# Local attention in bands of 32 queries, and the product of two weight matrices in half blocks between the pairs of heads

## The chip, the cores and the metric

One core of a Trainium2 chip runs the whole program. It has five engines that work at their own pace and meet at semaphores: TensorE (PE in the profile, its weight loads PEld), VectorE (DVE), ScalarE (ACT), GpSimd (POOL) and SyncE (SP, which here issues the loads and stores). Sixteen DMA engines move data between the memory outside (HBM) and the on-chip buffers. The metric is the device time of one execution in microseconds. Three runs of the kernel before took 763.36 us (median), 761.33 and 768.32.

## The reference

Everything is float32. For 4 batches of 8 heads, 576 positions and 64 columns per head, two attentions are added: one over means of 4 positions (144 of them), repeated to 576, and a local one in which a query sees the keys at a distance of at most 3.

```
pos = np.arange(S)
mask = np.abs(pos[:, None] - pos[None, :]) < factor          # factor = 4
scores = np.where(mask, scale * np.matmul(q, k.transpose(0, 1, 3, 2)), -1000000000.0)
...
x = (out_up + out_local).transpose(0, 2, 1, 3).reshape(B * S, H * D)   # 2304 x 512
h = (x @ w1) * (x @ w2) @ w3                                           # 512 -> 1024 -> 1024
x = h @ w_out                                                          # 1024 -> 512
```

After that a router picks one of 8 experts for each of the 2304 tokens; each expert is two matrix products with a ReLU between them (512 to 1024 to 512), scaled by the router's weight.

## The kernel before

The program has four stages in a row. **The fold** computes w3 x w_out (1024 x 1024 times 1024 x 512), so that the gated product needs one matrix less later. **The attention** goes through 16 pairs of heads (4 batches x 4). **The chunks** take 384 tokens at a time through w1, w2 and the folded matrix, with the router beside it. **The experts** come last. Only the first two stages, and the splitting of w1 and w2 that runs beside them, are touched.

Float32 products with a large contraction are made of three faster products: each matrix is split into a high part and a low part (high by a ScalarE copy into a rounded format, low by a subtraction), and PARTS lists the three products, high x high, high x low and low x high.

The fold has 8 row blocks of 128; block `f` takes 24 matmuls with 512 columns (`fold`, L640 to L648). The kernel before makes six blocks ahead of the attention and the last two between the scores of the first two pairs. Each block needs 512 KB of w3 (`load_w3`), split by ACT (`w3_hi`) and DVE (`w3_lo`), and all of w_out, 2 MB in 8 pieces (`wo_raw`). Its result is taken out of PSUM by ACT and DVE (`fold_hi`, `fold_lo`).

For a pair of heads the local attention is cut into 9 windows of 64 queries and 70 keys (`QW`, `KW`). TensorE makes the scores of the means and of the windows (`scores_means`, `scores_local`); DVE adds a mask of 0 and -1e9 (`band`), takes maxima, sums and divides (`max_means`, `max_local`, `norm`); ACT takes the exponentials (`exp_means`, `exp_local`, the latter window by window with the maximum as bias); TensorE transposes the probabilities (`transposes`, four groups), ACT copies them out of PSUM (`copy_transposes`), TensorE multiplies by the values (`values_local`, `values_means`), and DVE adds the two outputs into `x_t` (`combine`). The loops are software pipelined: while pair i is multiplied by its values, the scores of pair i+2 are made. POOL makes the means of q, k and v (`means_qk`, `means_v`) and, once per pair, the low part of a piece of w1 or w2 of 128 x 512 (`piece_lo`), whose high part is ACT's (`piece_hi`).

SP issues in program order; a wait for a buffer holds everything behind it. Per pair it loads q and k (`qk_b`, 128 rows of 4656 bytes), v for the means (`v_b`, in the code `v4_b`, 72 rows), v in windows (`vw_b`, 70 rows, each of 9 runs of 512 bytes) and a piece of w1 or w2 (`w_raw`, 128 rows of 2 KB). All of them are double buffered.

Of the kernel before, what the change touches and what calls it, by code (L numbers as in the profile page):

```python
# [23 lines left out]
F32 = mybir.dt.float32  # L24
# [3 lines left out]
ALU = mybir.AluOpType  # L28
# [33 lines left out]
def attention_moe_kernel(nc, qk, v, w1, w2, w3t, wo, wg_rows, wgt, ew1, ew2, out):  # L62
# [17 lines left out]
    KW = QW + 2 * PAD  # L80
# [7 lines left out]
    PIECE = 2 * KD * F // NT  # L88
# [4 lines left out]
    NW_O = KF  # L93
    WO_K = KF // NW_O
# [17 lines left out]
    wo_s = at("wo_s", [P, 2, KF, D], F32R, R)  # L112
    w3_s = [at(f"w3_s{b}", [P, 2, KF, P], F32R, R + 32768 + 8192 * b) for b in range(2)]
# [6 lines left out]
    vw_b = [at(f"vw_b{b}", [KW, NW, D2], F32, AT + 9344 + 4608 * b) for b in range(2)]  # L120
    v4_b = [at(f"v4_b{b}", [HD, 2, FACTOR, D2], F32, AT + 18560 + 4096 * b) for b in range(2)]
    ptl = at("ptl", [KW, NW, P], F32, AT + 26752)
    ptd = at("ptd", [HD, 2 * ND, P], F32, AT + 31360)

    x_t = at("x_t", [P, KD, N], F32, FO)
    wo_raw = at("wo_raw", [P, KF, D], F32, FO)
    w3_raw = [at(f"w3_raw{b}", [P, KF, P], F32, FO + 16384 + 4096 * b) for b in range(2)]
    e1_raw = at("e1_raw", [P, KD, FF], F32, FO)
    e2_raw = at("e2_raw", [P, KFF, D], F32, FO + 16384)

    qkm = [at(f"qkm{b}", [P, 2, QDP], F32, TMP + 1280 * b) for b in range(2)]
# [82 lines left out]
    with ExitStack() as ctx:  # L214
        def sem(name):
# [4 lines left out]
        SL_A = (NW + 1) // 2  # L220
        HALVES = ((0, SL_A), (SL_A, NW))
# [5 lines left out]
        O_D = NW * QW - 512  # L227
# [20 lines left out]
        s_masked, s_lmax, s_dmax, s_dmax0 = sem("s_masked"), sem("s_lmax"), sem("s_dmax"), sem("s_dmax0")  # L248
        s_lexp, s_dexp = sem("s_lexp"), sem("s_dexp")
# [67 lines left out]
        def _(sp):  # L317
            def load_w3(f, b):
                sp.dma_start(w3_raw[b][:], w3t[:, bass.ds(f * P, P)].rearrange("(k p) f -> p k f", p=P)
                             ).then_inc(s_w3[b], 16)  # L320
# [15 lines left out]
            load_w3(0, 0)  # L336
            for i in range(NW_O):
                sp.dma_start(wo_raw[:, WO_K * i:WO_K * (i + 1)],
                             wo.rearrange("(k p) n -> p k n", p=P)[:, WO_K * i:WO_K * (i + 1)]).then_inc(s_wo[i], 16)
            load_w3(1, 1)  # L340
            for b in range(2):
                sp.wait_ge(s_w3lo, b + 1)
                load_w3(2 + b, b)
            for i in range(2):
                load_qk(i, i)
                load_v4(i, i)
                load_vw(i, i)
            with sp.Fori(2, KF // 2) as j:
                for b in range(2):
                    sp.wait_ge(s_w3lo, 2 * j + b - 1)  # L350
                    load_w3(2 * j + b, b)


            sp.dma_start(w_raw[0][:], w1[0:P, 0:PIECE]).then_inc(s_wraw[0], 16)
            sp.dma_start(w_raw[1][:], w1[0:P, PIECE:2 * PIECE]).then_inc(s_wraw[1], 16)
# [8 lines left out]
            def later(j, w, row, last=False):  # L364
                for b in range(2):
                    i = 2 * j + b
                    sp.wait_ge(s_vm, i)
                    settled(sp)
                    load_v4(i, b)
                    if not last:  # L370
                        next_qk(i + 2, b)
                    sp.wait_ge(s_pvl, i - 1)
                    settled(sp)
                    load_vw(i, b)
                    sp.wait_ge(s_wlo, i - 1)
                    sp.dma_start(w_raw[b][:], w[bass.ds(row, P), b * PIECE:(b + 1) * PIECE]).then_inc(s_wraw[b], 16)

            for b in range(2):
                next_qk(2 + b, b)
            with sp.Fori(1, KD) as j:  # L380
                later(j, w1, j * P)
            with sp.Fori(KD, 2 * KD - 1) as j:
                later(j, w2, j * P - D)
            later(2 * KD - 1, w2, D - P, last=True)
# [75 lines left out]
        def _(po):  # L460
# [37 lines left out]

            def piece_lo(i, b):
                po.wait_ge(s_whi, i + 1)  # L500
                cols = bass.ds(i * PIECE, PIECE)
                nc.gpsimd.tensor_tensor(w_s[:, LO, cols], w_raw[b][:], w_s[:, HI, cols].bitcast(F32), ALU.subtract
                                        ).then_inc(s_wlo, 1)

# [4 lines left out]
            means_qk(0, 0, 0)  # L509
            means_qk(1, 1, 0)  # L510
            chain.leave(1)
            with po.Fori(0, PAIRS // 2 - 1) as j:
                chain.enter(j, 4)
                for b in range(2):
                    means_v(2 * j + b, b, j)
                    means_qk(2 * j + b + 2, b, j + 1)
                    piece_lo(2 * j + b, b)
                chain.leave(PAIRS // 2 - 1)
            for b in range(2):
                means_v(PAIRS - 2 + b, b, PAIRS // 2 - 1)  # L520
                piece_lo(PAIRS - 2 + b, b)
# [116 lines left out]
        def _(pe):  # L638

            def fold(f, b, first=False):  # L640
                pe.wait_ge(s_w3lo, f + 1)
                pe.wait_ge(s_foldfree, f + 1)
                for k in range(KF):
                    if first and k % WO_K == 0:
                        pe.wait_ge(s_wolo, k // WO_K + 1)
                    for n, (s, r) in enumerate(PARTS):
                        mm = nc.tensor.matmul(ps[:, FOLD_BANK + b, :], w3_s[b][:, s, k, :], wo_s[:, r, k, :],  # L647
                                              start=(k == 0 and n == 0), stop=(k == KF - 1 and n == 2))  # L648
                mm.then_inc(s_fold, 1)

            fold(0, 0, first=True)
            fold(1, 1)
            with pe.Fori(1, KF // 2 - 1) as j:
                for b in range(2):
                    fold(2 * j + b, b)

            def scores_local(i, b, n):
                pe.wait_ge(s_qk[b], n * 16 + 16)  # L660
                pe.wait_ge(s_masked, i * 2 + 2)
                settled(pe)
                for w in range(NW):
                    o = ps[:, w // SL_A, (w % SL_A) * KW:(w % SL_A + 1) * KW]
                    for h in (slice(0, DH), slice(DH, D2)):
                        mm = nc.tensor.matmul(o[h], qk_b[b][h, 0, PAD + QW * w:PAD + QW * (w + 1)],
                                              qk_b[b][h, 1, QW * w:QW * w + KW], start=True, stop=True)
                mm.then_inc(s_sl, 1)
# [11 lines left out]
            def transposes(i, b, groups):  # L680
                for g in groups:
# [4 lines left out]
                    if g == 2:  # L686
                        pe.wait_ge(s_dnorm, i + 1)
                    if g == 3:
                        pe.wait_ge(s_ptfree, NG * i + NG + 1)
# [848 lines left out]
```

## Time and profile before

| | us |
|---|---|
| median of three runs | 763.36 |
| the profiled execution | 764.09 |
| its span, first to last instruction | 762.3 |
| fold and start, up to the first pair's turn of the loop | 0 to 61.0 |
| loop over 14 pairs | 61.0 to 173.9 |
| last two pairs, up to the first product of the chunks | 173.9 to 183.45 |
| chunks and experts | 183.45 to 762.3 |

A time inside the span is counted from the first instruction. Busy times of PE count overlapping matmuls once. The durations of single matmuls (some 220 ns for small ones) contain their way through the array, so costs on PE are read from start to start of successive groups. What a DMA does is seen in three ways: when SP issues it, how many KB it has, and what share of the 16 DMA engines is busy in a stretch.

### The profile page before, as it was taken

The page shows a single profiled execution, that of the slowest core. Times are in us where ns is not written, and L with a number is a line of the kernel's source. Part 1 is how long each engine was busy: PE and PEld are TensorE (multiplying, and loading weights), DVE is VectorE, ACT ScalarE, POOL GpSimd, SP SyncE. Part 2 cuts the span into 40 slices and gives each one's busy share as a digit, 9 for nine tenths or more (in the row PEclk, how much of TensorE's full clock was granted, in tenths as well). Part 3 has the DMA queues.
Part 4 walks back from the last instruction along what each step waited for, and adds up shares of the span by engine and source line. Part 5 has one row for each costly group of instructions (what it writes and reads, how often), then busy time and mean ns, then how long its engine had stood idle before and what let it go on. Part 6 is the DMA issues. An engine that isn't in the chain of part 4 may idle for free.

```text
span 762.3 us, 14448 instructions
## 1 busy us (share of the span) xinstructions
PE 702.4 (92%) x5005; PEld 635.6 (83%) x5006; DVE 440.1 (58%) x961; ACT 301.8 (40%) x740; POOL 170.9 (22%) x180
## 2 busy tenths in 40 slices
PE   5998777888999999999999999797998999999993
PEld 4787666777989989999899898686888989899893
DVE  6368999994223746727647388451653665365350
ACT  5246777774222122211223114231544655355330
POOL 5207667663000010010100102112302203302101
PEclk9999999897999999999999999998999999999997
DMA  7836566543001011020010250207445465565300
GB/s 235 204 107 160 171 187 192 164 143 131 1 1 42 1 29 14 0 41 0 0 41 0 70 192 1 69 6 272 134 163 187 161 234 181 182 224 177 139 17 31
DMA packets 53652, 82.00 MB, mean 108 GB/s; under 512 B 10478, under 2 KB 28752, under 8 KB 53488
## 3 DMA queue, kind: packets, MB, share of 16 engines
q1 hardware_dynamic: 49120, 70.34, 29.8%
q0 software_dynamic: 4496, 11.18, 4.5%
q8 instruction: 22, 0.36, 0.2%
q14 instruction: 14, 0.11, 0.1%
HBM read 71.91 MB, written 11.18 MB: 109 GB/s over the span
## 4 chain that ended last, share of the span: by engine, by line
PE 67%; DVE 12%; DMA 7%; issue 7%; ACT 2%; POOL 1%; SPq 1%; DVEq 0%; POOLq 0%; ACTq 0%
PE ps L764 26%; PE ps L837 14%; PE ps L771 11%; PE ps L845 10%; PE ps L647 3%; DVE inv_all L1262 2%; DMA w_raw<-in_w3t 2%; DMA entry_g<-expert_lists 2%; DVE w_s L1208 1%; DVE sum_all L1257 1%; DMA xg<-x_rows,entry_g 1%; DVE x_t L1287 1%; DMA expert_lists<-entry,slot 1%; DVE max_d L1246 1%; DVE pl L1237 1%
## 5 line engine op out<-in xcount | busy, mean ns | idle before, releaser
L764 PE MATMUL ps<-x_s,w_s 128*128 128x384 f32 x1152 | 200.9, 334 | 1.0 <-DVEq L1396 1.0
L764 PEld LDWEIGHTS ps<-x_s,w_s 128*128 128x128 f32 x1152 | 199.9, 188 | 1.6 <-issue 1.2
L837 PE MATMUL ps<-x_s,w_s 128*128 128x256 f32 (+3 forms) x864 | 122.5, 302 | 5.0 <-DVE w_s L1208 2.2
L837 PEld LDWEIGHTS ps<-x_s,w_s 128*128 128x128 f32 x864 | 120.7, 193 | 7.0 <-issue 5.4
L845 PE MATMUL ps<-w_s,h_s 128*128 128x512 f32 x504 | 118.1, 394 | 0.0
L845 PEld LDWEIGHTS ps<-w_s,h_s 128*128 128x128 f32 x504 | 94.7, 190 | 19.4
L771 PE MATMUL ps<-w3o_s,h_s 128*128 128x512 f32 x432 | 102.0, 394 | 0.0
L771 PEld LDWEIGHTS ps<-w3o_s,h_s 128*128 128x128 f32 x432 | 81.2, 190 | 16.6
L1318 DVE TENSOR_TENSOR p_sb<-a_sb,ps 128x384 f32<-128x384 f32 x48 | 26.6, 554 | 117.0 <-ACT a_sb L1069 114.7
L1325 DVE CUSTOM_DVE_ANT_0 junk<-x_sb,wg 128x512 f32<-128x512 f32 x128 | 88.3, 690 | 4.1 <-DVE logits L1325 1.3
L1434 DVE SCALAR_TENSOR_TENSOR h_s<-ps,h_s 128x256 fp32r<-128x256 f32 (+3 forms) x72 | 32.7, 454 | 95.3 <-ACT h_s L1134 95.2
L1069 ACT COPY a_sb<-ps 128x384 f32<-128x384 f32 x48 | 23.1, 482 | 162.4 <-PE ps L764 162.4
L554 POOL DMA_INDIRECT expert_lists<-entry,slot x18 | 20.6, 1144 | 295.2 <-DVE slot L1361 291.6
L1208 DVE TENSOR_TENSOR w_s<-e_raw,w_s 128x512 fp32r<-128x512 f32 (+1 forms) x96 | 81.4, 868 | 8.3 <-ACT w_s L1087 5.0
L1134 ACT ACTIVATE h_s<-ps 128x256 fp32r<-128x256 f32 (+3 forms) x72 | 29.4, 408 | 65.4 <-PE ps L837 65.4
L647 PE MATMUL ps<-wo_s,w_s 128*128 128x512 f32 x192 | 46.7, 404 | 9.3 <-DVE wo_s L1208 8.4
L565 POOL DMA_INDIRECT xg<-x_rows,entry_g x22 | 22.7, 1032 | 133.2 <-DMA entry_g<-expert_lists 119.4
L647 PEld LDWEIGHTS ps<-wo_s,w_s 128*128 128x128 f32 x192 | 37.2, 196 | 17.3 <-issue 8.0
L590 POOL DMA_INDIRECT out<-y_sb,entry_y x24 | 25.8, 1075 | 63.5 <-ACT y_sb L1138 58.3
L1093 ACT CAST w_s<-e_raw 128x512 fp32r<-128x512 f32 x64 | 39.2, 612 | 0.0
L1138 ACT ACTIVATE y_sb<-ps,entry_y 128x512 f32<-128x512 f32 x24 | 16.1, 688 | 57.6 <-PE ps L845 57.6
L1000 ACT ACTIVATE pl<-pl,nmax_l 128x70 f32<-128x70 f32 x144 | 37.0, 353 | 0.0
(134 smaller groups left out, 770.0 us busy)
## 6 DMA issues: line engine op xcount, KB each, us to landing
e_raw<-in_ew SPq DMA_DIRECT2D x16, 2048.0 KB, 9.0
qk_b<-in_qk SPq DMA_DIRECT2D x16, 582.0 KB, 3.7
vw_b<-in_v SPq DMA_DIRECT2D x16, 315.0 KB
v_b<-in_v SPq DMA_DIRECT2D x16, 288.0 KB
x_rows<-x_sb SPq DMA_DIRECT2D x18, 256.0 KB, 4.4
w_raw<-in_w3t SPq DMA_DIRECT2D x8, 512.0 KB, 5.8
w_raw<-in_w SPq DMA_DIRECT2D x16, 256.0 KB, 4.1
wo_raw<-in_wo SPq DMA_DIRECT2D x8, 256.0 KB, 5.6
```

Source lines behind the costliest of these rows:

```text
L647: mm = nc.tensor.matmul(ps[:, FOLD_BANK + b, :], w3_s[b][:, s, k, :], wo_s[:, r, k, :], start=(k == 0 and n == 0), stop=(k == KF - 1 and n ...
L764: mm = nc.tensor.matmul(ps[:, 2 * (f % 2) + w, 0:C], w_s[:, s, col:col + P], x_s[:, r, k, :], start=(k == 0 and n == 0), stop=(k == KD - 1 ...
L771: mm = nc.tensor.matmul(ps[:, 4 + m, :], h_s[:, s, f, P * m:P * (m + 1)], w3o_s[:, r, f, :], start=(f == 0 and n == 0), stop=(f == KF - 1 ...
L837: mm = nc.tensor.matmul(ps[:, f % 2, 0:width], w_s[:, s, k * FF + f * P:k * FF + (f + 1) * P], x_s[:, r, k, c0:c0 + width], start=(k == 0 ...
L845: mm = nc.tensor.matmul(ps[:, 4 + m, :], h_s[:, s, f, P * m:P * (m + 1)], w_s[:, r, col:col + D], start=(f == 0 and n == 0), stop=(f == KF ...
L1000: ex = scaled(pl[b][:, w, :], pl[b][:, w, :], ACT.Exp, bias=nmax_l[:, w:w + 1])
L1093: copy(w_s[:, HI, col:col + D], e2_raw[:, f]).then_inc(s_e2hi, 1)
L1134: scaled(h_s[:, HI, f, c0:c0 + width], ps[:, f % 2, 0:width], ACT.Relu).then_inc(s_hhi, 1)
L1208: return tt(o, whole, hi.bitcast(F32), ALU.subtract)
L1318: tt(p_sb[f % 2][:], a_sb[f % 2][:], ps[:, 2 * (f % 2) + 1, 0:C], ALU.mult).then_inc(s_abfree, 1)
L1325: return nc.vector.tensor_tensor_reduce(out=junk[:], in0=x2_sb[m][:], in1=wg[:, e, :], scale=1.0, scalar=0.0, op0=ALU.mult, op1=ALU.add, a ...
L1434: stt(h_s[:, LO, f, c0:c0 + width], ps[:, f % 2, 0:width], 0.0, h_s[:, HI, f, c0:c0 + width].bitcast(F32), ALU.max, ALU.subtract).then_inc ...
```

## The change

Each window of 64 queries becomes two bands of 32 queries with 38 keys (`LW`, `KW`). Scores, mask, exponentials and sums of a pair then have 9 x 38 = 342 columns instead of 630, in one PSUM bank; the maximum is subtracted by a DVE instruction of its own, and ACT needs one exponential instruction for all windows instead of nine. TensorE makes 36 score matmuls and 36 value matmuls per pair with 38 and 32 columns, where there were 18 and 18 with 70 and 64. Two windows that stand 64 columns apart are transposed together (102 rows), so there are five window transposes instead of nine, and three groups instead of four.

The values of a band come from a new array `vwin`, which is laid out ahead of the launch: 38 rows for the even and 38 rows for the odd windows, which go to rows 0 to 37 and 64 to 101 of `vw_b` by two DMAs per pair (`load_vw`).

The fold is made in half blocks of 12 matmuls (`half_fold`): three half blocks and a fourth before the loop, the other twelve one behind the transposes of each of pairs 0 to 11. Each half block loads 256 KB of w3 (`load_half`, `next_half`), ACT makes its high part, POOL its low part (`w3_lo`). w_out is kept where w2 will stand, so w2 is now loaded as a whole (4 DMAs of 512 KB) once the last half block is done, and is split by ACT and DVE in the last pairs (`w2_hi`, `w2_lo`); the pieces of w1 go on as before through pairs 0 to 7. q and k are averaged three pairs ahead instead of two.

On TensorE, in the order of the program, one pair was (REGISTER_ALU and ISA rows set registers and mark waits that have been met; `scores_means` L676, `scores_local` L666, transposes L696 and L692, `values_local` L709, `values_means` L721):

```order
L676 MATMUL ps<-qkm_71 64x144 x6
L661 ISA
L666 MATMUL ps<-qk_b_57 64x70 x18
L689 REGISTER_ALU
L696 MATMUL ps<-ident,pd_77 72x128 x3
L709 MATMUL ps<-ptl,vw_b_59 64x64 x18
L715 REGISTER_ALU
L721 MATMUL ps<-ptd,vm_73 64x144 x4
L685 ISA
L692 MATMUL ps<-ident,pl_74 70x128 x9
L696 MATMUL ps<-ident,pd_76 72x128 x3
```

One pair of the loop is now (the same steps at L723, L713, L758, L770, L741 and L737, and the half block at L698):

```order
L723 MATMUL ps<-qkm_69 64x144 x6
L713 MATMUL ps<-qk_b_55 32x38 x36
L758 MATMUL ps<-ptl,vw_b_57 64x32 x36
L764 REGISTER_ALU
L770 MATMUL ps<-ptd,vm_66 64x144 x4
L732 ISA
L741 MATMUL ps<-ident,pl_72 102x128 x4
L737 MATMUL ps<-ident,pd_74 72x128 x3
L741 MATMUL ps<-ident,pl_72 38x128
L737 MATMUL ps<-ident,pd_74 72x128 x3
L698 MATMUL ps<-w_s,w_s_77 128x512 x12
```

The small matmuls have doubled in number, all transposes stand together, and twelve 512-column matmuls close the pair.

On SP's queue one pair in the loop was (an ISA row is a wait that has been met; sizes are rows x runs x elements):

```order
L323 ISA
L323 DMA qk_b_56<-in_qk 128x1164
L372 REGISTER_ALU
L333 REGISTER_ALU
L333 DMA vw_b_58<-in_v 70x9x128
L376 ISA
L376 DMA w_raw_82<-in_w 128x512
L327 ISA
L327 DMA v_b_61<-in_v 72x2x512
```

Behind `qk_b`, which heads the pair as before, there now stand:

```order
L361 REGISTER_ALU
L329 ISA
L329 DMA w_r_80<-in_w3t 128x4x128
L366 REGISTER_ALU
L347 ISA
L347 DMA vw_b_56<-in_vwin 38x1280
L347 ISA
L347 DMA vw_b_56<-in_vwin 38x1024
L340 ISA
L340 DMA v_b_58<-in_v 72x2x512
L350 ISA
L350 DMA w_r<-in_w 128x512
```

A half block of w3 (`w_r_80`), whose wait is for a half block of the fold that is done, has come ahead of the values, and the values are two DMAs of 38 rows.

At the end of SP's loads for the attention (pairs 13 to 15) there now stands:

```order
L336 DMA qk_b_55<-in_qk 128x1164
L347 DMA vw_b_57<-in_vwin 38x1280
L347 DMA vw_b_57<-in_vwin 38x1024
L340 DMA v_b_59<-in_v 72x2x512
L413 DMA w_r<-in_w 128x1024 x4
L347 DMA vw_b_56<-in_vwin 38x1280
L347 DMA vw_b_56<-in_vwin 38x1024
L340 DMA v_b_58<-in_v 72x2x512
L347 DMA vw_b_57<-in_vwin 38x1280
L347 DMA vw_b_57<-in_vwin 38x1024
L340 DMA v_b_59<-in_v 72x2x512
```

The four DMAs of w2 (L413) stand ahead of the values of the last two pairs; before there were pieces of 128 x 512 behind each pair's values.

The diff, cut to its core:

```diff
@@ sizes, banks, places @@
-    KW = QW + 2 * PAD
+    LW = QW // 2
+    KW = LW + 2 * PAD
+    NH = (NW + 1) // 2
+    KR = QW + KW
...
-    PIECE = 2 * KD * F // NT
+    PIECE = D
+    NP1 = KD * F // PIECE
+    W2 = KD * F
+    HK = KF // 2
+    NHALF = 2 * KF
...
-        GROUPS = ((3, range(0, 4), ()), (4, range(4, 8), ()), (7, range(8, NW), range(0, ND)),
-                  (3, (), range(ND, 2 * ND)))
+        GROUPS = ((3, range(0, 4), ()), (4, range(4, NH), range(0, ND)), (7, (), range(ND, 2 * ND)))
-        FOLD_BANK = 5
+        FOLD_BANK = 1
+        PLACES = [NH * (n % 2) + n // 2 for n in range(NW)]
@@ SP @@
+            def load_half(f, part, q):
+                sp.dma_start(w3_r[q][:], w3t[HK * P * part:HK * P * (part + 1), bass.ds(f * P, P)
+                                             ].rearrange("(k p) f -> p k f", p=P)).then_inc(s_w3[q], 16)
...
             def load_vw(i, b):
-                sp.dma_start(vw_b[b][:], bass.AP(v.tensor, i * (SP_ * D2),
-                                                 [[D2, KW], [QW * D2, NW], [1, D2]])).then_inc(s_vw[b], 16)
+                for odd, n in ((0, NH), (1, NW // 2)):
+                    sp.dma_start(vw_b[b][QW * odd:QW * odd + KW, 0:n], vwin[i, odd, :, 0:n]).then_inc(s_vw[b], 16)
...
+            def next_half(i, b, f):
+                sp.wait_ge(s_half, i + 3)
+                settled(sp)
+                load_half(f, b, b)
+            def next_v(i, b):
+                sp.wait_ge(s_pvl, i - 1)
+                settled(sp)
+                load_vw(i, b)
+                sp.wait_ge(s_vm, i)
+                settled(sp)
+                load_v4(i, b)
+            load_qk(0, 0)
+            load_half(0, 0, 0)
+            for i in range(HK):
+                load_wo(i)
+            load_half(0, 1, 1)
+            for i in range(HK, KF):
+                load_wo(i)
+            load_half(1, 0, 2)
+            load_qk(1, 1)
+            load_half(1, 1, 3)
+            load_v4(0, 0)
+            load_vw(0, 0)
...
+            with sp.Fori(1, KD) as j:
                 for b in range(2):
                     i = 2 * j + b
+                    next_qk(i + 2, b)
+                    next_half(i, b, j + 2)
+                    next_v(i, b)
+                    sp.wait_ge(s_whi, i - 1)
+                    settled(sp)
+                    load_w1(j, b)
+            for i in range(2 * KD, PAIRS):
...
+                if i == PAIRS - 3:
+                    sp.wait_ge(s_half, NHALF)
+                    for k in range(KD):
+                        sp.dma_start(w_r[:, W2 + F * k:W2 + F * (k + 1)], w2[P * k:P * (k + 1), :]
+                                     ).then_inc(s_w2raw[k], 16)
@@ POOL @@
+            def w3_lo(h, q):
+                po.wait_ge(s_w3hi, h + 1)
+                nc.gpsimd.tensor_tensor(w3_s[q][:, LO], w3_r[q][:], w3_s[q][:, HI].bitcast(F32), ALU.subtract
+                                        ).then_inc(s_w3lo, 1)
...
+                    means_v(i, b, j)
+                    means_qk(i + 3, 1 - b, j + 1 + b)
+                    w3_lo(i + 5, 1 - b)
+                    piece_lo(i, b)
@@ PE @@
+            def half_fold(f, part, q, bank, first=False):
+                for k in range(HK * part, HK * (part + 1)):
+                    if first:
+                        pe.wait_ge(s_wolo, k + 1)
                     for n, (s, r) in enumerate(PARTS):
+                        mm = nc.tensor.matmul(ps[:, bank, :], w3_s[q][:, s, k - HK * part, :],
+                                              w_s[:, r, W2 + D * k:W2 + D * (k + 1)],
                                               start=(k == 0 and n == 0), stop=(k == KF - 1 and n == 2))
+                mm.then_inc(s_half, 1)
...
             def pair(i, b, n, ahead=2, fold=True):
                 if ahead == 2:
                     scores(i + 2, b, n + 1)
-                transposes(i, b, (3,))
                 values_local(i, b, n)
                 values_means(i, b)
                 if ahead:
                     transposes(i + 1, 1 - b, (0, 1, 2))
+                if fold:
+                    if b == 0:
+                        pe.wait_ge(s_foldfree, n + 2)
+                    pe.wait_ge(s_w3lo, i + 3)
+                    settled(pe)
+                    half_fold(n + 2, b, b, FOLD_BANK)
+            scores(0, 0, 0)
+            pe.wait_ge(s_w3lo0, 1)
+            half_fold(0, 0, 0, 5, first=True)
+            pe.wait_ge(s_w3lo0, 2)
+            half_fold(0, 1, 1, 5, first=True)
+            transposes(0, 0, (0, 1, 2))
+            half_fold(1, 0, 2, 6)
+            scores(1, 1, 0)
+            half_fold(1, 1, 3, 6)
@@ ACT, in pair @@
+                    exp_means(i + 2, b)
+                if w3:
+                    w3_hi(1 - b, n + 1 + b)
+                take_means(i)
...
+                scaled(pl[b][:, :, 0:KW], pl[b][:, :, 0:KW], ACT.Exp).then_inc(s_lexp, 1)
@@ DVE, in max_local @@
+                tt(probs, probs, nmax_l[:].unsqueeze(2).to_broadcast([P, NW, KW]), ALU.add).then_inc(s_lmax, 1)
...
+            w3_lo(0, 0)
+            for i in range(HK):
+                wo_lo(i)
+            max_means(0)
+            dve.wait_ge(s_band, 1)
+            dve.wait_ge(s_plzero, 2)
+            max_local(0, 0)
+            w3_lo(1, 1)
+            wo_lo(HK)
+            norm(0, s_dnorm, pd[0][:], NW, ND, SD, 1)
+            wo_lo(HK + 1)
+            wo_lo(HK + 2)
+            norm_local(0, 0)
+            wo_lo(HK + 3)
+            fold_lo(0, 5)
```

## Rows read from the trace of the kernel before

**Rows 1.** The page: the span and its instructions.
```profile
span 762.3 us, 14448 instructions
```

**Rows 2.** Busy time by stretch: PE, PEld, DVE, ACT, POOL; PEclk, DMA share, GB/s.
```profile
0.00:61.02 61.02, 51.73 (x300) 42.27 (x301) 32.39 (x52) 26.75 (x59) 17.17 (x25) 1.00 0.62 177
61.02:173.91 112.89, 90.22 (x1499) 75.95 (x1498) 109.05 (x208) 83.63 (x308) 75.98 (x71) 0.91 0.58 170
```

**Rows 3.** Timeline, TensorE at the start: start, us, line, operation; the last: first chunk product.
```profile
44.48 0.95 PE L676 MATMUL ps<-qkm 64*64 64x144 f32 x12
45.26 1.26 PE L666 MATMUL ps<-qk_b 64*64 64x70 f32 x36
46.45 5.75 PE L647 MATMUL ps<-wo_s,w_s 128*128 128x512 f32 x24
54.12 1.18 PE L692 MATMUL ps<-ident,pl 128*70 128x128 f32 x9
55.13 0.49 PE L696 MATMUL ps<-ident,pd 128*72 128x128 f32 x3
63.45 1.27 PE L709 MATMUL ps<-ptl,vw_b 70*64 70x64 f32 x36
64.55 0.66 PE L721 MATMUL ps<-ptd,vm 72*64 72x144 f32 x8
183.45 1.82 PE L764 MATMUL ps<-x_s,w_s 128*128 128x384 f32 x9 [0.97 <-DVEq L1396]
```

**Rows 4.** Timeline, VectorE at the start: low parts of w_out, softmax of pair 0.
```profile
6.99 7.25 DVE L1208 TENSOR_TENSOR wo_s<-wo_raw,wo_s 128x512 fp32r<-128x512 f32 x8
47.39 0.60 DVE L1246 TENSOR_REDUCE max_d<-ps 128x3 f32<-128x432 f32 x1
49.66 0.16 DVE L1262 TENSOR_SCALAR inv_all<-sum_all 128x3 f32<-128x3 f32 x1
52.86 0.81 DVE L1266 TENSOR_TENSOR pl<-pl,inv_all 128x630 f32<-128x630 f32 x1
```

**Rows 5.** Groups in the loop, 61.02 to 173.91: busy us, mean ns, idle before.
```profile
L1262 DVE TENSOR_SCALAR inv_all<-sum_all 128x3 f32<-128x3 f32 x14 | 13.4, 960 | 0.0
L1266 DVE TENSOR_TENSOR pd<-pd,inv_all 128x432 f32<-128x432 f32 x14 | 13.6, 974 | 0.5
L502 POOL TENSOR_TENSOR w_s<-w_raw,w_s 128x512 f32 x14 | 18.8, 1345 | 37.1 <-ACT w_s L1033 37.1
```

**Rows 6.** The page's DMA issues: count, KB each, median us from issue to landing.
```profile
qk_b<-in_qk SPq DMA_DIRECT2D x16, 582.0 KB, 3.7
vw_b<-in_v SPq DMA_DIRECT2D x16, 315.0 KB
v_b<-in_v SPq DMA_DIRECT2D x16, 288.0 KB
w_raw<-in_w SPq DMA_DIRECT2D x16, 256.0 KB, 4.1
```

**Rows 7.** Timeline of SP's queue, one pair's loads.
```profile
153.30 0.33 SPq L323 DMA_DIRECT2D qk_b<-in_qk  x1
154.94 0.34 SPq L333 DMA_DIRECT2D vw_b<-in_v  x1
155.48 0.34 SPq L376 DMA_DIRECT2D w_raw<-in_w  x1
156.10 0.34 SPq L327 DMA_DIRECT2D v_b<-in_v  x1
```

**Rows 8.** Busy time by short stretch; the last two numbers are DMA share, GB/s.
```profile
155.00:156.00 1.00, 1.00 (x12) 0.87 (x9) 1.00 (x3) 1.00 (x6) 0.71 (x1) 1.00 1.03 391
158.60:159.50 0.90, 0.46 (x5) 0.26 (x3) 0.90 (x2) 0.90 (x3) 0.86 (x1) 1.00 0.77 228
93.40:94.40 1.00, 0.85 (x28) 0.70 (x23) 0.93 (x3) 1.00 (x6) 0.92 (x2) 1.00 0.73 231
2.90:9.00 6.10, 0.62 (x2) 0.56 (x3) 3.15 (x3) 3.37 (x5) 5.25 (x6) 1.00 1.04 342
```

More of the change, by code:

```diff
@@ L372, in later @@
[L372 to L383, printed above, removed]
@@ L648, in fold @@
                                               start=(k == 0 and n == 0), stop=(k == KF - 1 and n == 2))
[L649 to L655, printed above, removed]
+                mm.then_inc(s_half, 1)
             def scores_local(i, b, n):
                 pe.wait_ge(s_qk[b], n * 16 + 16)
-                pe.wait_ge(s_masked, i * 2 + 2)
+                pe.wait_ge(s_masked, i + 1)
@@ L662, in scores_local @@
                 settled(pe)
[L663 to L667, printed above, removed]
+                for n_, w in enumerate(PLACES):
+                    for half in range(2):
+                        q0 = QW * w + LW * half
+                        for h in range(2):
+                            r = slice(DH * h, DH * (h + 1))
+                            o = slice(QW * h + LW * half, QW * h + LW * (half + 1))
+                            mm = nc.tensor.matmul(ps[o, 0, n_ * KW:(n_ + 1) * KW], qk_b[b][r, 0, PAD + q0:PAD + q0 + LW],
+                                                  qk_b[b][r, 1, q0:q0 + KW], start=True, stop=True)
@@ L737, in pair @@
                     transposes(i + 1, 1 - b, (0, 1, 2))
+                if fold:
[9 more added lines that the diff above has]
+            half_fold(0, 1, 1, 5, first=True)
             pe.wait_ge(s_const, 1)
[L740 to L741 removed]
+            transposes(0, 0, (0, 1, 2))
+            pe.wait_ge(s_w3lo, 1)
+            half_fold(1, 0, 2, 6)
             scores(1, 1, 0)
[L743 to L745 removed]
+            pe.wait_ge(s_w3lo, 2)
+            half_fold(1, 1, 3, 6)
+            with pe.Fori(0, KF - 2) as j:
                 for b in range(2):
                     pair(2 * j + b, b, j)
[L748 to L752 removed]
+            for i in range(2 * KF - 4, PAIRS):
+                pair(i, i % 2, i // 2, ahead=min(2, PAIRS - 1 - i), fold=False)
+            pe.wait_ge(s_wlo, NP1)
+            pe.wait_ge(s_w2lo, KD)
             def products(c):
@@ L1043, in pair @@
                     exp_local(i + 2, b)
+                if piece:
+                    piece_hi(i, b, n)
                 if ahead:
                     copy_transposes(i + 1, (0, 1, 2))
-            for i in range(2):
-                exp_means(i, i)
-                exp_local(i, i)
-                if i == 0:
-                    fold_hi(KF - 2, 0)
-            copy_transposes(0, (0, 1, 2))
-            fold_hi(KF - 1, 1)
-            piece_hi(0, 0, 0)
-            with act.Fori(0, PAIRS // 2 - 1) as j:
-                for b in range(2):
-                    pair(2 * j + b, b, j)
-            pair(PAIRS - 2, 0, PAIRS // 2 - 1, ahead=1)
-            copy_transposes(PAIRS - 1, (3,))
+                if fold and b == 1:
+                    fold_hi(n + 2, FOLD_BANK)
+            w3_hi(0, 0)
+            for i in range(HK):
+                wo_hi(i)
+            w3_hi(1, 0)
+            wo_hi(HK)
+            exp_means(0, 0)
+            wo_hi(HK + 1)
+            exp_local(0, 0)
+            wo_hi(HK + 2)
+            wo_hi(HK + 3)
+            w3_hi(2, 0)
+            fold_hi(0, 5)
+            copy_transposes(0, (0, 1, 2))
+            w3_hi(3, 0)
+            w3_hi(0, 1)
+            exp_means(1, 1)
+            exp_local(1, 1)
+            fold_hi(1, 6)
+            with act.Fori(0, NP1 // 2) as j:
+                for b in range(2):
+                    pair(2 * j + b, b, j, piece=True)
+            for i in range(NP1, PAIRS - 1):
+                if i >= PAIRS - 3:
+                    for k in range(2):
+                        w2_hi(2 * (i - PAIRS + 3) + k)
+                pair(i, i % 2, i // 2, ahead=min(2, PAIRS - 1 - i), w3=i + 5 < NHALF, fold=i + 4 < NHALF)
             nc.scalar.sem_inc(s_ab, 1)
@@ L1523 @@
                  ((0, 0), (pad, pad), (0, 0)))
+    wide, half, rows = 64, 32, 32 + 2 * pad
+    at = _np.zeros((2, rows, (S // wide + 1) // 2, 2), dtype=_np.int64)
+    for odd in range(2):
+        for j in range(at.shape[2]):
+            for x in range(2):
+                at[odd, :, j, x] = _np.minimum(wide * (at.shape[2] * odd + j) + half * x, S + 2 * pad - rows) + _np.arange(rows)
+    vwin = vp[:, at]
     laid = {
-        "qk": qk, "v": vp, "w1": moe_w1, "w2": moe_w2, "w3t": moe_w3.T, "wo": moe_w_out,
+        "qk": qk, "v": vp, "vwin": vwin, "w1": moe_w1, "w2": moe_w2, "w3t": moe_w3.T, "wo": moe_w_out,
         "wg": moe2_w_gate, "wgt": moe2_w_gate.T, "ew1": moe2_w1, "ew2": moe2_w2,
```

352 lines of the change are left out of this document (170 added, 182 removed).

## The prediction

> **What bounds the kernel now.** I read the busy times by stage first, then TensorE's and VectorE's timelines, then the DMA issues with the busy share of the DMA engines. The change ends at the first product of the chunks, at 183.45 of a span of 762.3 us [rows 1, 3]; nothing behind it is altered, so that one moment decides. The stages ahead of it are the start with six folded blocks up to 61.02, then 14 turns of the loop in 112.89 us, 8.06 us each [rows 2]. In the loop VectorE is busy 109.05 of 112.89 us, TensorE 90.22: VectorE bounds it. Part of its time is waiting: dividing three sums takes 0.16 us when POOL is quiet [rows 4] and 0.96 us in the loop's mean [rows 5]. TensorE has a granted clock of 0.91 there, between its levels of 1.2 and 2.4 GHz, and its work in a pair, from start to start, is 0.78 for the scores of the means, 1.19 for those of the windows, 1.10 for the values, 0.66 for the means' values, 1.01 for nine transposes and about 0.6 for twice three more: 5.3 us [rows 3].
>
> **What matters for the loads.** In three stretches one kind of load is alone or nearly so [rows 7, 8]. With q and k (128 rows) under way, all DMA engines are busy: share 1.03, 391 GB/s. With the 72-row load of v, which is the last of its pair, the share is 0.77, and 0.73 in another pair; 231 GB/s. That is 12 of 16 (0.75). Rows dealt out five to an engine would have kept 15 of 16 busy (0.94). So a load seems to use a number of engines that divides its rows: 16 for 128, 12 for 72. For 38 rows the only such number up to 16, beside 1, is 2.
>
> The Trainium skill says so too (DMA: Bandwidth & Descriptors, "Why a DMA increments its semaphore by 16 and not by 1"): a DMA issued from SP goes to the largest number of engines up to 16 that divides both sides' slowest dimension, the lowest-numbered ones. The two shares agree; no run here shows 38 rows yet. By that rule the sum is the one below; without it the rival "all sixteen" is the forecast.
>
> **The change, part by part.**
>
> *The start.* Before the loop TensorE needs scores, four half blocks and transposes. It is VectorE that comes late: w_out's first pieces are there at 6.99 [rows 4], half a block's low part (512 columns) takes some 0.7 us and comes twice, eight low parts of w_out 7.25 us [rows 4]. Pair 0's softmax ran from 47.39 to 53.67, 6.3 us; with 342 columns for 630 in four passes and one more pass it is near 5. About 1 us goes for the mask, which POOL now makes behind the first means. 7 + 1.4 + 7.25 + 5 + 1 = 21.6. Behind it TensorE has 0.5 of the last products, 1.1 of transposes, 2.87 for a half block (24 matmuls took 5.75 [rows 3]), 2.4 of scores and 2.87 again: 31.4 us for the start, 4 us either way, against 61.02. That is 29.6 gained.
>
> *A pair on TensorE.* Twice as many small matmuls with about half the columns: the scores and values took 1.19 and 1.10 us. If columns decide, that stays 2.3 us; if the instruction decides, it becomes 4.6. I take 4.0, nearer to the upper end, as weight loads double too. With 0.78, 0.66, 1.2 for eleven transposes (five wider ones at 0.12) and 2.87 for the half block: 9.5 us. So the half block isn't hidden on TensorE; it is moved, and TensorE passes VectorE, whose pair falls to some 5.3 us before waits. That 9.5 us is the price of a pair if nothing else is late.
>
> The skill (TensorEngine Tiling, "Instruction Overhead") has some 60 cycles of overhead for each matmul, so that one column costs as much as 60. At 2.4 GHz that is an estimate of 3.6 us for the small ones instead of 4.0, and 747 instead of 752 us for the first rival; no row here has so few columns.
>
> *Costed at nothing.* ACT's eight fewer exponentials and VectorE's narrower passes lie under TensorE's 9.5 us. POOL's new low part, 1.35 us, falls into its idle 37.1 us, 2.65 a pair [rows 5]. Splitting w2 in the last pairs (four of about 1.05 and 1.23 us on ACT and DVE) lies under the wait for the values, next; without that cover it would be 2 to 3 us.
>
> *The loads.* The values of a pair are 38 x 5120 and 38 x 4096 bytes, 350 KB, instead of 315 KB. On two engines at 391/16 = 24.4 GB/s each that is 7.2 us; at 231/12 = 19.3 GB/s it is 9.1; spread over sixteen, 0.9. I take 7.2, since the rows are long, like those of q and k. These two engines also carry their sixteenth or twelfth of the rest, in issue order: q and k 582 KB at 391 GB/s, 1.52 us; v at 231, 1.28; half a block of w3, 256 KB at the start's 342, 0.77; a piece of w1 the same [rows 6, 8]. That is 11.5 us a pair for pairs up to 7, 10.8 up to 11, 10.0 after that. It is more than TensorE's 9.5, so the values become late.
>
> *The sum.* SP may issue the values of pair i when the half block of pair i-2 is done. Pair 0 ends at 31.4 + 9.5 = 40.9. With 1.1 us to the first byte and the half of w3 in front, pair 2's values are on the chip at 50.0 (wanted at 53.2), pair 3's at 61.5 (62.7), pair 4's at 73.1 (72.2): from here the two engines set the pace. Pair 8 comes at 73.1 + 4 x 11.5 = 119.1, pair 11 at 151.5, pairs 12 and 13 at 161.5 and 171.5. Then v (1.3) and w2 are queued ahead of the last two: 2 MB at 342 GB/s, 6.1 us, so 178.9; pair 14 at 186.1, pair 15, behind another v, at 194.6. With 0.4 us to land, 2.0 for its values, 0.66 for the means and 0.98 as before to the first product: 198.6 against 183.45, 15.2 us later. The profiled execution took 764.09, so 779.3; the median of the runs is 0.7 lower: **779 us**. With 9.1 instead of 7.2 us it would be 14 x 1.9 = 27 more; the start's 4 us go through one to one. Its own range is 768 to 800.
>
> **Rivals.**
>
> *All sixteen engines* (faster). If 38 rows are spread, by the array's own layout or because a long row is cut, nothing is late but TensorE: 31.4 + 12 x 9.5 + two pairs of 7 (no half block) + 9.5 for the last two as before + 3 for splitting w2 = 171.9, 11.5 earlier: 752. With the small matmuls' two ends, 738 to 759, since VectorE with its waits ends the gain near 8.3 us a pair. It decides as soon as the two engines' load falls below 9.5 us, that is, the values below 5.2 us, so from three engines on. Against it: the 0.77 and 0.73. Chance 0.19.
>
> *POOL and VectorE take turns* (no change). VectorE's division of three sums and the scaling behind it (0.97 us in the mean for some 0.6 of work) are held up while POOL works [rows 4, 5]. POOL's 75.98/14 = 5.4 us a pair [rows 2] become 6.8, VectorE gets one more instruction that reads two buffers. 6.8 and some 2.5 of such work on VectorE make 9.3; with waits 10.5 a pair, 12 us more than 752: 764. The skill (SBUF — State Buffer, "SBUF: two separate sides") calls it an exclusive lock on a shared port pair, held for a whole instruction; the 0.16 and 0.96 us agree. Decides only if the loads don't. Chance 0.07.
>
> *A lighter form of the forecast*: the two engines run above 24.4 GB/s while the others rest, or the start ends before 28: 758 to 768. Chance 0.08. The forecast itself has 0.66.
>
> **From these to the chances.** Some 1 per cent (7.6 us) is what a measurement of this kernel tells from no change. Slower by more than that, above 771: 0.62 (the forecast without its lower edge). Faster, below 755.7: 0.16 (the first rival without its upper edge). Within: 0.22. The range of 8 in 10 reaches from the first rival's 752 to 800.
>
> **What will show it.** In the profile after: a load of 38 rows with a DMA share near 2/16 while it is alone; TensorE idle ahead of the values' matmuls in pairs 4 to 15, released by a DMA of the values; turns of about 11.5 us, then 10.8; a start that ends near 31; small matmuls near 2.0 us for 36. I am wrong if the values land within 4 us of their issue, if the loop's turns are near 9.5 us with TensorE busy through them, or if the wait stands ahead of the scores instead (q and k late) or of the half block (POOL late).

## The result and the profile after

The changed kernel took 783.22 us (median of four runs, 781.67 to 785.04); the kernel before, measured beside it, 765.84 (four runs, 761.33 to 780.89). Medians here are of all runs, ratios of those in the faster of two states that executions of this program show (the 780.89 is in the slower one). Ratio 1.0225, 95% interval 1.0180 to 1.0269: slower, by some 17 us; the interval leaves open only whether it is a little less or more than 2%. The forecast was 779 us, 15 us slower.

The profiled execution took 781.67 us, 17.6 more than that of before. The page's first line, against [rows 1]:

```profile
span 779.9 us, 16224 instructions
```

The first product of the chunks, the moment that the forecast is about, moved from 183.45 [rows 3] to 205.28. TensorE's timeline of the changed kernel (start, us, line, operation, then idle time ahead and what ended it): pairs 4 and 5, then pairs 14 and 15 and the first product.

```profile
74.46 0.95 PE L723 MATMUL ps<-qkm 64*64 64x144 f32 x12
75.35 0.85 PE L713 MATMUL ps<-qk_b 64*32 64x38 f32 x72
78.88 2.24 PE L758 MATMUL ps<-ptl,vw_b 38*64 38x32 f32 x72 [2.69 <-DMA vw_b<-in_vwin]
82.71 1.23 PE L770 MATMUL ps<-ptd,vm 72*64 72x144 f32 x8 [1.60 <-POOL vm L516]
86.11 4.49 PE L698 MATMUL ps<-w_s,w_s 128*128 128x512 f32 x12
90.53 0.95 PE L723 MATMUL ps<-qkm 64*64 64x144 f32 x12
91.41 0.85 PE L713 MATMUL ps<-qk_b 64*32 64x38 f32 x72
92.22 1.35 PE L758 MATMUL ps<-ptl,vw_b 38*64 38x32 f32 x72
93.50 0.71 PE L770 MATMUL ps<-ptd,vm 72*64 72x144 f32 x8
95.31 3.05 PE L698 MATMUL ps<-w_s,w_s 128*128 128x512 f32 x12
98.28 0.95 PE L723 MATMUL ps<-qkm 64*64 64x144 f32 x12
...
191.46 2.35 PE L758 MATMUL ps<-ptl,vw_b 38*64 38x32 f32 x72 [6.66 <-DMA vw_b<-in_vwin]
198.97 1.35 PE L758 MATMUL ps<-ptl,vw_b 38*64 38x32 f32 x72 [0.71 <-DMA vw_b<-in_vwin]
205.28 0.98 PE L825 MATMUL ps<-x_s,w_s 128*128 128x384 f32 x2 [0.75 <-DVE x_s L1281]
```

Pair 4's turn lasts from 74.46 to 90.53, 16.1 us: its values' matmuls wait for their load, then the means' values wait for POOL, which had v late: SP issues v behind the values, and POOL's wait for it stands below. Pair 5's turn waits for nothing and takes 7.75 us. The loop goes on like that, one long turn and one short; values of pair 4 start at 78.88, of pair 12 at 167.26, that is 11.05 us a pair.

The loop as busy times (columns as in [rows 2], whose loop row it answers; here 13 turns, up to the start of pair 13's, 10.72 us each for 8.06), then waits up to the first product (us in total, times, longest), and one group of VectorE in the loop (busy us, mean ns, idle before):

```profile
34.39:173.70 139.31, 114.45 (x2421) 93.78 (x2420) 95.38 (x192) 57.60 (x181) 74.20 (x69) 0.86 0.49 153
```
```profile
PE ps L758 <- DMA vw_b<-in_vwin: 20.1, 8, 6.7
PE ps L770 <- POOL vm L516: 17.8, 12, 3.0
POOL half_v L515 <- DMA v_b<-in_v: 77.5, 14, 11.4
```
```profile
L1334 DVE TENSOR_SCALAR inv_all<-sum_all 128x3 f32<-128x3 f32 x13 | 7.0, 541 | 0.0
```

VectorE, which had hardly any idle time before, is busy in 95 of 139 us; its division of three sums is down from a mean of 0.96 us [rows 5] to 0.54. It no longer decides.

Now the loads. Short stretches of the changed kernel (last numbers: DMA share, GB/s): while TensorE and POOL stand still and what is on its way are the values of pairs 14 and 15, and later, while those of pair 15 are alone.

```profile
187.00:191.00 4.00, 0.00 (x0) 0.00 (x0) 0.00 (x0) 0.41 (x1) 0.00 (x0) 0.66 0.13 50
195.00:198.00 3.00, 3.00 (x18) 2.21 (x15) 1.85 (x3) 1.21 (x4) 0.00 (x0) 0.50 0.12 50
```

A share of 0.13 is 2 of 16 engines (0.125), and 50 GB/s is 25 for each. With [rows 8] this makes three sizes: 128 rows 1.03, 72 rows 0.77, 38 rows 0.13. The page's DMA issues (KB each, median us to landing) show what lies on the same engines, against [rows 6], where q and k took 3.7:

```profile
qk_b<-in_qk SPq DMA_DIRECT2D x16, 582.0 KB, 12.3
```

SP's queue shows why the wait stands in every second pair: these are the issues of the values of pairs 4, 5, 6 and 7.

```profile
67.74 0.72 SPq L347 DMA_DIRECT2D vw_b<-in_vwin  x2
...
75.57 0.73 SPq L347 DMA_DIRECT2D vw_b<-in_vwin  x2
...
91.57 0.71 SPq L347 DMA_DIRECT2D vw_b<-in_vwin  x2
...
99.38 0.73 SPq L347 DMA_DIRECT2D vw_b<-in_vwin  x2
```

Pair 4's are issued at 67.74 and used at 78.88, 11.1 us later. Pair 5's are issued one short turn later, queue behind them, and are wanted only after pair 4's long turn, at 92.22, 16.7 us on. Pair 6's go out at 91.57 and are used at 102.14, 10.6 us later. Two loads of some 11 us each make two turns.

### The profile page after: what moved, and what is told of

Same layout as the page of the kernel before. It is cut to its first block, busy times and chain, and to the rows that moved or that the text cites. A ratio compares the mean times of both kernels' runs of the same rounds, so it can differ in the third digit from the quotient of the medians.

```text
span 779.9 us, 16224 instructions
## 1 busy us (share of the span) xinstructions
PE 705.3 (90%) x6093; PEld 634.5 (81%) x6094; DVE 423.3 (54%) x945; ACT 268.9 (34%) x600; POOL 176.8 (23%) x191
## 4 chain that ended last, share of the span: by engine, by line
PE 73%; DMA 13%; DVE 4%; POOL 3%; issue 2%; SPq 2%; ACT 1%; POOLq 0%; DVEq 0%
PE ps L825 26%; PE ps L898 15%; PE ps L906 13%; PE ps L832 11%; DMA v_b<-in_v 10%; PE ps L698 4%; DVE w_s L1281 2%; PE ps L890 1%; DMA xg<-x_rows,entry_g 1%; SPq L347 1%; PE ps L737 1%; PE ps L770 1%; PE ps L741 1%; POOL half_v L515 1%; DMA expert_lists<-entry,slot 1%
## 5 line engine op out<-in xcount | busy, mean ns | idle before, releaser
L898 PE MATMUL ps<-x_s,w_s 128*128 128x256 f32 (+3 forms) x864 | 120.8, 300 | 2.0 <-DVE w_s L1281 1.1
L698 PE MATMUL ps<-w_s,w_s 128*128 128x512 f32 x192 | 57.4, 451 | 5.0 <-DVE w_s L1281 5.0
L698 PEld LDWEIGHTS ps<-w_s,w_s 128*128 128x128 f32 x192 | 40.5, 221 | 16.1 <-DVE w_s L1281 7.3
L758 PE MATMUL ps<-ptl,vw_b 38*64 38x32 f32 x1152 | 25.4, 236 | 21.3 <-DMA vw_b<-in_vwin 20.1
L758 PEld LDWEIGHTS ps<-ptl,vw_b 38*64 38x64 f32 x1152 | 23.9, 153 | 23.1 <-issue 22.8
L1166 ACT CAST w_s<-e_raw 128x512 fp32r<-128x512 f32 x64 | 39.1, 612 | 0.0
## 6 DMA issues: line engine op xcount, KB each, us to landing
qk_b<-in_qk SPq DMA_DIRECT2D x16, 582.0 KB, 12.3
```

Of the source, the lines that this page charges most:

```text
L698: mm = nc.tensor.matmul(ps[:, bank, :], w3_s[q][:, s, k - HK * part, :], w_s[:, r, W2 + D * k:W2 + D * (k + 1)], start=(k == 0 and n == 0) ...
L758: mm = nc.tensor.matmul(ps[r, 5 + odd, o:o + LW], vw_b[b][k, w, half, r], ptl[k, w, c:c + LW], start=True, stop=True)
L898: mm = nc.tensor.matmul(ps[:, f % 2, 0:width], w_s[:, s, k * FF + f * P:k * FF + (f + 1) * P], x_s[:, r, k, c0:c0 + width], start=(k == 0 ...
L1166: copy(w_s[:, HI, col:col + D], e2_raw[:, f]).then_inc(s_e2hi, 1)
```

## Experiments

e1 to e4 ran on one chip, e5 to e8 on another. In e7 TensorE had a granted clock of 0.53 between 500 and 520 us, in e1 0.85, in experts whose code is the same; the part behind the first product took 588.0 us in e7 and 577.4 in e1. The kernel before took 766.02 and 767.50 us on the two chips, so the chip alone doesn't explain this, and its cause stays open. Totals are compared with before on the same chip, and between the two groups only the first product is. Each first product is read from one execution, and the end of the start alone, 31.5 to 34.4 us, can move it by up to 2.9.

**e1, e2, e3: the count of rows.** The array of the values and its two loads per pair get 39, 46 or 48 rows for 38; the added rows aren't read by any matmul. With 39 (46 and 48 alike):

```diff
-    vw_b = [at(f"vw_b{b}", [KR, NH, 2, D2], ...
+    vw_b = [at(f"vw_b{b}", [QW + 39, NH, 2, D2], ...
-    sp.dma_start(vw_b[b][QW * odd:QW * odd + KW, 0:n], vwin[...])
+    sp.dma_start(vw_b[b][QW * odd:QW * odd + 39, 0:n], vwin[...])
-    at = _np.zeros((2, rows, ...   # host layout of vwin
+    at = _np.zeros((2, 39, ...
```

> The values' loads get one more row each (39, the last one repeated and never read), nothing else changes. Theory (a load uses a number of DMA engines that divides its rows): 13 engines instead of 2, the values land within about 4 us of their issue, TensorE never waits for them, a pair falls from 11.4 us to the 7.8 to 8.5 us of the pairs that did not wait, the first product of the chunks moves from 205 to 158 to 168, the time to 737 to 750 us. Rival (TensorE with the half block, or POOL and VectorE in turns, set the pace, and the wait for the values only stands where theirs would): 770 us or more, with a new wait in its place.

> 46 rows per load, eight more than needed, never read; 46 again has only 2 as a divisor up to 16. Theory: still 2 engines, and 424 KB a pair instead of 350: 8.7 us instead of 7.2, 1.5 us more for each of some 13 pairs, so about 803 us. Rival (small row counts are slow because of the fixed cost of a load, not by bytes per engine): 783 as before; rival (more rows use more engines): faster than 783.

> 48 rows per load, ten more than needed, never read: 26% more bytes than 38 rows. Theory: 16 engines, 442 KB in about 1.2 us, so the same as with 39 rows, 737 to 750 us. Rival (bytes decide): slower than 783.

| rows | KB a pair | engines, largest divisor up to 16 | first product | median us | ratio to before (95%) |
|---|---|---|---|---|---|
| 38 | 342 | 2 | 205.28 | 783.22 | 1.0225 (1.0180 to 1.0269) |
| 39 | 351 | 13 | 162.03 | 744.61 | 0.9768 (0.9680 to 0.9857) |
| 46 | 414 | 2 | 222.75 | 805.81 | 1.0537 (1.0479 to 1.0595) |
| 48 | 432 | 16 | 165.40 | 744.14 | 0.9718 (0.9667 to 0.9770) |

One row more takes 38.6 us away; eight more add 22.6; ten more take 39.1 away, with 26% more bytes (before took 765.84 us beside the 38 rows and 766.02 beside the others). Bytes, layout and the number of loads can't do that; the divisors can. TensorE's waits with 39 rows, from 31.73 to 162, hold no load any more:

```profile
PE ps L758 <- DVE x_t L1361: 3.9, 2, 2.4
PE ps L758 <- DVEq L1393: 2.8, 1, 2.8
PE ps L741 <- DVE pl L1338: 2.6, 5, 0.7
PE ps L770 <- POOL vm L516: 2.3, 3, 1.0
```

The Trainium skill (DMA: Bandwidth & Descriptors, "Why a DMA increments its semaphore by 16 and not by 1") gives this rule, with 13, 2 and 16 engines for 39, 46 and 48 rows. The four times agree with it. No stretch in e1 or e3 has a values' load alone, so no DMA share shows 13 or 16; the counts of packets on the pages do. In this order, for 38, 39, 46 and 48 rows and for e7 below (32 and 6):

```profile
DMA packets 44185, 82.53 MB, mean 106 GB/s; under 512 B 10382, under 2 KB 18576, under 8 KB 44016
DMA packets 44569, 82.67 MB, mean 112 GB/s; under 512 B 10734, under 2 KB 18928, under 8 KB 44400
DMA packets 44441, 83.70 MB, mean 105 GB/s; under 512 B 10382, under 2 KB 18576, under 8 KB 44272
DMA packets 44953, 84.00 MB, mean 113 GB/s; under 512 B 10830, under 2 KB 19024, under 8 KB 44784
DMA packets 44825, 82.53 MB, mean 110 GB/s; under 512 B 11022, under 2 KB 19216, under 8 KB 44656
```

The packets under 512 B grow by 352, 0, 448 and 640, which is 11, 0, 14 and 20 for each of the 32 loads of values. If every engine that takes part in a DMA ends it with one such packet, these are exactly 13, 2, 16, and 16 and 6 engines in place of 2. That reading of the small packets is an inference; the pages don't name them.

**e7: the same bytes in two pieces.** 38 rows again, nothing added, but each load cut into 32 and 6 rows.

```diff
-    sp.dma_start(vw_b[b][QW * odd:QW * odd + KW, 0:n], vwin[i, odd, :, 0:n]).then_inc(s_vw[b], 16)
+    for r0, r1 in ((0, 32), (32, KW)):
+        sp.dma_start(vw_b[b][QW * odd + r0:QW * odd + r1, 0:n], vwin[i, odd, r0:r1, 0:n]).then_inc(s_vw[b], 16)
-    pe.wait_ge(s_vw[b], n * 32 + 32)
+    pe.wait_ge(s_vw[b], n * 64 + 64)
```

> The 38 rows and the bytes of the change as they are, but each band's values loaded as 32 rows and 6 rows, by two DMAs. Theory (the count of rows in one DMA decides on how many engines it goes: 16 and 6 for 2): no wait for the values, first product near 162 to 165, 741 to 748 us. If the bytes, the layout of the new array or the position in SP's queue made the values late: 780 to 786.

First product 161.70, as expected; 753.42 us against 767.50 of before, ratio 0.9851 (0.9784 to 0.9918). The time expected, 741 to 748, is missed behind the first product (588.0 us, above), not in the attention. The same 342 KB, in twice as many DMAs, bring the first product 43.6 us earlier.

**e4: is it the half block?** With 38 rows, only one of the twelve matmuls of each half block in the loop runs.

```diff
+    if bank == FOLD_BANK and (k - HK * part, n) != (HK - 1, 2):
+        continue
     for ... mm = nc.tensor.matmul(ps[:, bank, :], w3_s[q]..., w_s...)
```

> 38 rows, as in the changed kernel, but each half block in the loop makes one of its 12 matmuls; six of eight row blocks of the folded matrix are left out, so the tokens are routed otherwise and only the time up to the first product of the chunks is read. Theory (two DMA engines set the pace): the 2.7 us a pair that TensorE saves turn into waits for the values; the first product moves from 205 by 8 us at most. Rival (TensorE sets the pace): 12 x 2.7 = 32 us earlier, 173.

First product 200.61, 4.67 us earlier, of which 1.3 lie in the start (33.05 for 34.39). Twelve half blocks without eleven of twelve matmuls would have saved some 33 us (12 times 2.97, from the start of L698 to that of the next turn, less one matmul each) if TensorE set the pace. That time went into waiting. TensorE's waits in e4:

```profile
PE ps L773 <- POOL vm L516: 28.8, 15, 2.5
PE ps L761 <- DMA vw_b<-in_vwin: 21.9, 13, 6.3
```

The same two waits as in the changed kernel, 50.7 us for 37.9. So the loads bound the loop, with the half block's matmuls or without.

**e5: and once the loads are spread?** The same edit with 39 rows.

> 39 rows in the loads of the values, and of the twelve matmuls of each half block in the loop only the last one runs (its output isn't the reference's; the later stages work on other numbers, so only the first product of the chunks is read, 162.0 with 39 rows and whole half blocks). Theory, that once the loads are spread VectorE with its waits for POOL sets the pace: TensorE's missing 2.6 us a pair gain little, first product between 152 and 162. Rival, that TensorE with its half block sets it: 12 times 2.6 = 31 us, down to VectorE's own work of some 5.2 us a pair, so first product between 125 and 140.

First product 160.17 for 162.03: TensorE didn't set the pace in e1 either. What did shows in ten turns of e1's loop, 8.53 us each, without the first and the last (columns as above, then groups of VectorE):

```profile
43.92:129.19 85.27, 80.00 (x1871) 65.66 (x1871) 81.09 (x140) 42.39 (x141) 61.63 (x56) 0.98 0.68 199
```
```profile
L1338 DVE TENSOR_TENSOR pl<-pl,inv_all 128x342 f32<-128x342 f32 x10 | 17.3, 1729 | 0.3
L1338 DVE TENSOR_TENSOR pd<-pd,inv_all 128x432 f32<-128x432 f32 x10 | 16.3, 1631 | 0.3
...
L1316 DVE TENSOR_TENSOR pl<-pl,nmax_l 128x342 f32<-128x342 f32 x10 | 5.2, 516 | 0.3
```

VectorE is busy 81.09 of 85.27 us. Of two multiplications over 342 and 432 columns each takes some 1.7 us, while an addition over the same 342 columns takes 0.52. They are being held up, and e6 and e8 show by what.

**e6: less work for POOL.** 39 rows; POOL makes a quarter of w3's low part in the loop, and the matmuls use that quarter four times.

```diff
-    w3_lo(i + 5, 1 - b)
+    w3_lo(i + 5, 1 - b, slice(0, 1))
-    ... w3_s[q][:, s, k - HK * part, :],
+    ... w3_s[q][:, s, 0 if s == LO else k - HK * part, :],
```

> 39 rows, and POOL makes only a quarter of the low part of w3 in the loop, which the matmuls then use for all four quarters (its output isn't the reference's; only the first product is read). POOL has some 1.0 us less a pair and nothing else changes. Rival of the forecast, that POOL and VectorE take turns and this sets the pace once the loads are spread: VectorE's long multiplications (1.6 us) get shorter and the first product comes 8 to 12 us earlier than 162.0, 150 to 154. If TensorE or VectorE's own work sets it: 160 to 163.

First product 152.91, 9.1 us earlier, inside the 8 to 12 of the second rival. Only POOL's instruction was made shorter (1.32 to 0.47 us), yet VectorE's multiplications became shorter too, and the loop is TensorE's:

```profile
43.89:129.70 85.81, 85.59 (x2058) 70.81 (x2058) 80.44 (x153) 46.35 (x154) 57.76 (x63) 1.00 0.75 217
```
```profile
L1338 DVE TENSOR_TENSOR pl<-pl,inv_all 128x342 f32<-128x342 f32 x10 | 14.1, 1412 | 0.3
L1338 DVE TENSOR_TENSOR pd<-pd,inv_all 128x432 f32<-128x432 f32 x11 | 10.3, 934 | 0.4
```

TensorE is busy 85.59 of 85.81 us at a granted clock of 1.00, in eleven turns of 7.80. That is the pace that the changed kernel reaches in its short turns.

**e8: that work on VectorE.** 39 rows; VectorE makes the low part in the loop, between the sum of the attentions and the local division (with a semaphore of its own for TensorE).

```diff
     means_qk(i + 3, 1 - b, j + 1 + b)          # POOL
-    w3_lo(i + 5, 1 - b)
     combine(i, hp, batch)                      # VectorE
+    if half:
+        w3_lo(i + 5, 1 - b)
```

> 39 rows, and the low part of w3 in the loop by VectorE, behind the sum of the two attentions, instead of POOL: POOL has 1.3 us less a pair, VectorE one instruction of some 0.7 us more. If POOL's work holds up VectorE: VectorE's two multiplications of 1.6 us fall by more than 0.7 together, first product 154 to 160, 737 to 743 us. If VectorE's own instructions set the pace: 0.7 us more in each of 11 pairs, first product near 170, 752 us.

First product 156.97, 5.1 us earlier than e1, though VectorE got an instruction more (0.91 us each). The start had ended at 34.13, against 31.73 in e1, so from there on it is 7.5 us (122.84 for 130.30). The two multiplications fell to 0.61 and 1.13 us, 1.6 together. The time expected is missed as in e7: 749.46 us, ratio 0.9792 (0.9706 to 0.9878), and 589.8 us behind the first product.

```profile
L1337 DVE TENSOR_TENSOR pl<-pl,inv_all 128x342 f32<-128x342 f32 x11 | 12.4, 1125 | 0.4
L1279 DVE TENSOR_TENSOR w_s<-w_r,w_s 128x512 fp32r<-128x512 f32 x10 | 9.1, 906 | 0.0
...
L1337 DVE TENSOR_TENSOR pd<-pd,inv_all 128x432 f32<-128x432 f32 x10 | 6.1, 608 | 0.3
```

Four versions with spread loads and the whole computation (39 rows, 48 rows, 32 and 6, low part by VectorE) beat both kernels, by 1.5 to 2.8% against before; only with 48 rows does the whole interval lie beyond 2%. Which of them is best their totals don't settle, since the intervals overlap; by the first product it is the last.

## Why the prediction was right

**A load's rows set its engines: right.** That came from two shares of before, 1.03 and 0.77 [rows 8], and held for 38 (share 0.13), and by their times and packets for 39, 46, 48 and for 32 and 6. The size was right as well: 7.2 us was forecast for a pair's values alone, and 350 KB at the 50 GB/s above are 7.0.

**The pace: nearly right, by the sum of the two engines' loads.** Between pairs whose matmuls waited for their load it was 11.4 us a pair from pair 4 (78.88) to pair 8 (124.38), where the sum has 11.5, and 10.7 from there to pair 13 (177.66), where it has 10.5. The sum had even turns; they came as one of 14 to 16 and one of some 8, as the issues above show.

**The first product: 205.28 for 198.6.** By steps: the start ended at 34.39 for 31.4 (+3.0); pair 4's values came 2.8 us later still, the waits beginning with pair 2 (2.06 us at 55.41), not pair 4; pairs 4 to 8 gave back 0.5; pairs 8 to 13 lost 0.9, pairs 13 to 15 gained 1.8 (198.97 for 194.6 in all); from there 6.3 us for 4.0, since the means' values waited 2.98 us for POOL. Its v, pair 15's own, is issued behind that pair's values (181.84 after 179.82); the sum counted pair 14's v ahead of them and left this one out. That is 6.7 together. Behind the first product the run was 4.2 us shorter than before (574.6 for 578.85), which nobody forecast. So it is luck that the profiled execution missed by only 2.4 us (781.67 for 779.3).

**The start.** The sum's 31.4 is what e1 has (31.73). In the changed kernel TensorE ran at a granted clock of 0.50 between 22.3 and 26, behind an idle time of 3.43 us and two shorter ones; in e1, with much the same idle times, at 1.00. e3 and e8, whose loads are spread, had the 0.50 too and starts of 34.13, so the two engines aren't the cause. The same stretch in both, the changed kernel first:

```profile
22.30:26.00 3.70, 3.65 (x15) 2.99 (x15) 0.69 (x1) 1.43 (x4) 0.00 (x0) 0.50 0.34 122
```
```profile
22.30:26.00 3.70, 3.70 (x22) 3.20 (x23) 0.69 (x1) 2.71 (x7) 0.14 (x1) 1.00 0.79 194
```

**TensorE's pair: mis-sized, with no effect on the time.** The small matmuls were taken at 4.0 us, between 2.3 and 4.6. They take 0.81 (scores, 91.41 to 92.22) and 1.28 (values, 92.22 to 93.50), 2.1 in all: twice the instructions and half the columns cost less than before (1.19 and 1.10 [rows 3]). So the pair takes 7.75 us and not 9.5. It is hidden under the loads. In the Trainium skill (TensorEngine Tiling, "Instruction Overhead") each matmul has some 60 cycles; at 2.4 GHz 72 of them, as the trace counts the scores, would be an estimate of 1.8 us, and 36, as the program counts them, one of 0.9. The trace's 0.81 decides against the first, which the prediction's 3.6 us rests on; it is near the second.

**The first rival, all sixteen engines: its mechanism is e1, its size came near by chance.** 752 us was forecast and 744.61 came. Its sum put the first product at 171.9 with 9.5 us for TensorE's pair; with 7.75 in the twelve turns it would have been 12 times 1.75 = 21 us earlier, 150.9. e6 has 152.91. e1 has 162.03, since there **the second rival** holds: POOL and VectorE take turns, forecast at 12 us, measured 9.1 (e1 against e6, where three quarters of one of POOL's instructions are gone). The prediction kept the two rivals apart; once the loads are spread both work at the same time, and the mistakes in their sizes partly cancel. The lock that the Trainium skill describes (SBUF — State Buffer, "SBUF: two separate sides") would do what e6 and e8 show, multiplications of 1.63 us that fall to 0.93 and 0.61 when POOL has less to do; the traces name no lock.

**Costed at nothing.** Splitting w2 lay under the values' wait, as forecast: TensorE idles 6.66 us ahead of pair 14's values for a DMA, not for VectorE or ACT.

## What to carry to other kernels

Before a tile's rows are changed, look at the DMA share of its load where it is alone, and at the divisors of the new count: here 38 rows against 39 or 48 decided between 2% slower and 2 to 3% faster, and padding to 48 paid although it adds 26% of bytes. A load on few engines also holds up every other load of those engines (q and k from 3.7 to 12.3 us), so the waits show in several places, and only the DMA share of a stretch where the load is alone names the cause. When one bound is taken away, cost the rivals together: what is left is the next of them, not the best case.

## What the runs showed that was not expected

SP's own issue becomes long while the two engines are behind. Two loads of the values are normally issued in 0.71 to 0.73 us (above); in the changed kernel, behind w2's four loads, it took 5.36, and in e1, at the same place with the loads spread, 0.75. The changed kernel:

```profile
165.68 3.19 SPq L413 DMA_DIRECT2D w_r<-in_w  x4
168.98 5.36 SPq L347 DMA_DIRECT2D vw_b<-in_vwin  x2
```

Behind a wait TensorE's own work took longer as well. After pair 4's waits (2.69 and 1.60 us idle) the transposes and the half block ran at a granted clock of 0.59 and the half block took 4.49 us; in pair 5, without a wait, at 1.00 and 3.05:

```profile
83.87:90.53 6.66, 6.66 (x25) 5.24 (x24) 2.97 (x6) 2.77 (x7) 2.92 (x3) 0.59 0.13 51
93.50:98.28 4.78, 4.78 (x34) 3.75 (x31) 4.62 (x9) 3.25 (x9) 4.23 (x4) 1.00 0.87 244
```

Here that cost is hidden by the loads as well. Why the clock was lower in the experts of e7 than of e1, and in the start of the changed kernel, e2, e3 and e8 (0.50 between 22.3 and 26) than of e1, e5, e6 and e7 (1.00), stays open.
